# Loading the expert up weights from ScalarE's queue, one DMA per expert, in place of quarters from SyncE's queue

### Which function is being tuned?

```python
# attention: B, H, S, D = 4, 8, 768, 48
for t in range(S):
    y[:, :, t] = einsum('bhd,bhde->bhe', r_t, state + u * k_t v_t)
    state = w_t * state + k_t v_t
x = y.transpose(0, 2, 1, 3).reshape(3072, 384)
# soft experts: phi (384, 32), w1 (8, 384, 1024), w2 (8, 1024, 384)
logits = x @ phi
d = softmax(logits, axis=0); slot_input = (d.T @ x).reshape(8, 4, 384)
for e in range(8):
    slot_out[e] = relu(slot_input[e] @ w1[e]) @ w2[e]
x = softmax(logits, axis=1) @ slot_out.reshape(32, 384)
# feed-forward: w_in (384, 2048), w_out (2048, 384)
h = relu(x @ w_in)
return (h * h) @ w_out
```

### What was edited?

The quarters are given up: each expert's `w1` is one DMA of 1,536 KB. All eight are issued by ScalarE between its other instructions. In rounds 0, 1 and 2 one expert is issued after the copies that spread the decay products; in the last round three more are issued at the same place, after a wait for VectorE's second update of each stream, and the last two after the last copy of the top level, ahead of the copies of `k_tok`. SyncE's queue no longer carries `w1` and loses the waits that stood before those loads.

```diff
-        W1_PARTS = 4
-
-        def load_w1(eng, e, part):
-
-            at = slice(FF // W1_PARTS * part, FF // W1_PARTS * (part + 1))
-            eng.dma_start(w1_sb[:, e, :, at], w1_v[e][:, :, at]).then_inc(w1_loaded, 16)
+        def load_w1(eng, e0, e1):
+            for e in range(e0, e1):
+                eng.dma_start(w1_sb[:, e], w1_v[e]).then_inc(w1_loaded, 16)
...
-            def whole_nat(rd, s, e=NE):
+            def whole_nat(rd, s):
                 for x in (2, 0, 1):
                     for h in range(2):
                         next_nat(rd, s, x, h)
-                    if x < 2 and e < W1_EARLY:
-                        load_w1(sp, e, 2 * s + x)
...
             for rd in range(ROUNDS):
-                if rd == ROUNDS - 1:
-                    sp.wait_ge(t_full, t_use[rd, 1, 1, 1] + 1)
-                    for s in range(2):
-                        sp.wait_ge(level_mm[s], 6 * rd + 1)
-                        sp.wait_ge(updated[s], 6 * rd + 1)
-                        sp.wait_ge(y_mm[s], rd - 1)
-                    for e in range(W1_EARLY, NE - 2):
-                        for part in range(W1_PARTS):
-                            load_w1(sp, e, part)
...
                 for s in range(2):
-                    whole_nat(rd + 2, s, rd)
+                    whole_nat(rd + 2, s)
...
-            sp.wait_ge(w_pair, 6 * (ROUNDS - 1))
-            for s in range(2):
-                sp.wait_ge(y_mm[s], ROUNDS - 1)
-                sp.wait_ge(w_spread[s], ROUNDS - 1)
-            for e in range(NE - 2, NE):
-                for part in range(W1_PARTS):
-                    load_w1(sp, e, part)
...
             pe.wait_ge(slot_ready, 1)
-            pe.wait_ge(w1_loaded, 16 * W1_PARTS * NE)
+            pe.wait_ge(w1_loaded, 16 * NE)
...
                 for s in range(2):
                     spread_w(rd, s)
+                if rd < W1_EARLY:
+                    load_w1(act, rd, rd + 1)
+                if rd == ROUNDS - 1:
+                    for s in range(2):
+                        act.wait_ge(updated[s], 6 * rd + 2)
+                    load_w1(act, W1_EARLY, NE - 2)
...
                 top_level_out(rd, 1)
                 if ahead:
                     widen(rd + 1, 1, 1)
+                if rd == ROUNDS - 1:
+                    load_w1(act, NE - 2, NE)
```

### What does the profiler show before the change?

The page is one execution under the profiler, slowest core; times in us unless marked ns, Lnnn a source line. Parts: engine busy times, 40 slices in busy tenths (PEclk is TensorE's granted clock), DMA queues, the critical chain, the costliest instruction groups (busy, mean ns, idle before and its releaser), DMA issues.

```text
span 545.2 us, 18788 instructions
## 1 busy us (share of the span) xinstructions
PE 483.3 (89%) x7850; PEld 423.2 (78%) x7850; DVE 334.7 (61%) x583; ACT 332.6 (61%) x689; POOL 13.7 (3%) x21
## 2 busy tenths in 40 slices
PE   5868979798979798778798789999999999999996
PEld 3657768677867676777334289999999999999996
DVE  8687878786878788644441276555555555555552
ACT  4777686867777778353213276656565656565653
POOL 9000000000000000000000000000000000000000
PEclk9998999998999999789899979999999999999999
DMA  8775484846362624862999430101010101010101
GB/s 168 131 166 118 95 199 79 203 84 112 63 111 57 110 47 121 274 190 60 315 400 373 173 115 1 45 1 44 1 44 2 43 0 44 0 44 0 44 1 43
DMA packets 129388, 56.24 MB, mean 103 GB/s; under 512 B 103328, under 2 KB 128928, under 8 KB 128928
## 3 DMA queue, kind: packets, MB, share of 16 engines
q1 hardware_dynamic: 126112, 54.53, 38.1%
q10 hardware_dynamic: 3200, 0.59, 0.6%
HBM read 50.38 MB, written 4.72 MB: 101 GB/s over the span
## 4 chain that ended last, share of the span: by engine, by line
PE 74%; ACT 13%; issue 7%; DVE 3%; SPq 1%; ACTq 1%; DMA 0%; DVEq 0%
PE bank L730 12%; PE bank L732 12%; PE bank L731 12%; PE lbank L474 5%; ACT wide L825 5%; PE ybank L508 5%; PE bank L720 4%; PE ybank L524 4%; PE tbank L425 4%; PE lbank L491 3%; PE bank L669 2%; PE bank L646 2%; PE tbank L438 2%; ACT wl L766 2%; PE ybank L455 1%
## 5 line engine op out<-in xcount | busy, mean ns | idle before, releaser
L730 PE MATMUL bank<-wo_high,h_high 128*128 128x384 f32 x384 | 129.4, 337 | 1.6 <-DVE h_low L1228 1.4
L731 PE MATMUL bank<-wo_low,h_high 128*128 128x384 f32 x384 | 128.9, 336 | 0.0
L732 PE MATMUL bank<-wo_high,h_low 128*128 128x384 f32 x384 | 128.9, 336 | 0.0
L974 ACT ACTIVATE h_relu<-bank 128x384 f32<-128x384 f32 x128 | 62.9, 491 | 74.2 <-PE bank L720 73.7
L1226 DVE CAST h_high<-h_sq 128x384 fp32r<-128x384 f32 x128 | 46.0, 359 | 96.4 <-PE bank L732 87.7
L1062 DVE TENSOR_TENSOR rk<-rk,wl 112x768 f32<-112x768 f32 x80 | 76.2, 952 | 37.2 <-PE lbank L474 24.6
L730 PEld LDWEIGHTS bank<-wo_high,h_high 128*128 128x128 f32 x384 | 72.6, 189 | 3.0 <-issue 2.5
L1228 DVE TENSOR_TENSOR h_low<-h_sq,h_high 128x384 fp32r<-128x384 f32 x128 | 71.5, 558 | 4.4
L731 PEld LDWEIGHTS bank<-wo_low,h_high 128*128 128x128 f32 x384 | 72.5, 189 | 0.0
L732 PEld LDWEIGHTS bank<-wo_high,h_low 128*128 128x128 f32 x384 | 72.5, 189 | 0.0
L978 ACT ACTIVATE h_sq<-h_relu 128x384 f32<-128x384 f32 x128 | 67.4, 527 | 4.1
(11 more groups left out here) (123 smaller groups left out, 517.5 us busy)
## 6 DMA issues: line engine op xcount, KB each, us to landing
w_sb<-in_moe_w_dram SPq DMA_DIRECT2D x32, 384.0 KB, 5.3
w_hi<-in_moe_w_dram SPq DMA_DIRECT2D x16, 384.0 KB, 9.0
v_tok<-in_v_dram SPq DMA_DIRECT2D x32, 144.0 KB, 3.0
w_lo<-in_moe_w_dram SPq DMA_DIRECT2D x1, 4608.0 KB, 16.4
out_dram<-o_sb SPq DMA_DIRECT2D x8, 576.0 KB, 3.0
nat<-in_r_dram SPq DMA_DIRECT2D x62, 72.0 KB, 2.5
nat<-in_k_dram SPq DMA_DIRECT2D x62, 72.0 KB, 2.7
nat<-in_w_dram SPq DMA_DIRECT2D x60, 72.0 KB, 2.5
```

The costliest lines, as they stand in the source:

```text
L730: nc.tensor.matmul(acc, hi, wo_high[:, fb, :], start=(fb == 0), stop=False)
L731: nc.tensor.matmul(acc, hi, wo_low[:, fb, :], start=False, stop=False)
L732: last = nc.tensor.matmul(acc, lo, wo_high[:, fb, :], start=False, stop=(fb == NF - 1))
L974: nc.scalar.activation(h_relu[fb % 2][:], h_bank[fb % 2][:, 0:GT * P], ACT.Relu).then_inc(relu_done, 1)
```

### How long did it take before?

| | |
|---|---|
| profiled execution | 547.0 us, span 545.2 us |
| PE busy (TensorE matmuls) | 483.3 us, 89% of the span |
| DVE busy (VectorE) | 334.7 us, 61% |
| ACT busy (ScalarE) | 332.6 us, 61% |
| chain that ended last | PE 74%, ACT 13%, issue 7%, DVE 3% |
| loads of `w1` | 32 issues of 384 KB on SyncE's queue, median 5.3 us to landing |
| DMA over the span | 56.24 MB, mean 103 GB/s |

### What happened to the run time?

The kernel now needs 1.1% more time.

The kernel after took 551.29 us (median of four executions, 550.23 to 552.9), beside 545.18 us for the kernel before. The ratio is 1.0109, with a 95% interval of 1.0074 to 1.0145: 1.1% slower, about 6 us. The ratios in this document are the ones on record with their intervals; the quotient of the two medians can differ from them by some 0.3%.

What follows compares the result with a forecast made beforehand. Loads arrive in time and cost only by disturbing TensorE's short matmuls, dependent on ScalarE and VectorE. Terms -5 + 3.5 + 1 + 1.5 = +1 us gave 546.5 us, range 541 to 553 us.

Steps and rivals of the forecast that it cites:

- likeliest case: Whole kernel: time within 0.5% of the kernel before, chance 0.40; faster by over 0.5% had 0.25, slower 0.35.
- The early loads, allowed 1.5 us: Rounds 0 to 2: 0.5 us of ScalarE per whole load, and 1.5 MB in one 4 us stretch; +1.5 us in all.
- The last round, -5 + 3.5 us: Last round: stall and low clock at 219 to 227 us vanish (-5 us), largely return from 231 us (+3.5 us).
- Two issues ahead of the copy of `k_tok`, +1 us: End of attention stage: last two issues on ScalarE delay the chain's `k_tok` copy, 0.49 us each, +1 us.
- The opposite case, ScalarE held because its queue is full, 552 us: Later issues on ScalarE: a full queue holds it (1.83 us at most for one issue before), giving about 552 us.

### Why was the prediction right in its range and wrong in its likeliest case?

The prediction gave 546.5 us with a range of 541 to 553 us and held no change for the likeliest case (0.40, against 0.35 for slower). The time was 551.3 us: inside the range, but 1.1% slower. That the range held is owed to its width of 12 us; the sum itself was off by about 5 us.

**The main cause.** Three whole loads of 1.5 MB are issued in rounds 0 to 2 just before TensorE runs through its densest small matmuls, and under the second and third of them the packet that brings its next instructions comes late. With these three loads alone changed, the kernel was slower by a ratio of 1.0078 (1.0049 to 1.0108), some 4.3 us of the 6. In the third of these rounds the instruction packet moved 5.25 us after the spreading copies instead of 3.00 us, TensorE stood for 2.94 us instead of 0.60 us in the middle of a loop that has no wait, and then worked at a granted clock of 0.57 over four microseconds where it had been 1.00. In the round before, it stood for 2.60 us instead of 0.81 us, and at 0.50 for six microseconds. With all three moved to the start of the next round, 14 to 17 us later, and the rest of the change kept, the loss was gone (0.9994, 0.9957 to 1.0031). With half of their bytes moved there the ratio was 1.0036 (1.0006 to 1.0066).

**The early loads, allowed 1.5 us: the term that was mis-sized.** The mechanism was named, four spread quarters becoming one stretch of 4 us, but only for its length. Half a microsecond of ScalarE was charged for each issue, which didn't occur, and nothing for a stall, although the stall of 2.30 us in the last round was counted at full price. What was missed is that TensorE already stopped for 0.60 and 0.81 us in this very loop with no burst near: it runs out of instructions there anyway, so a later packet lengthens the stop. Measured: 4.3 us with these loads alone changed, and about 6 us between the whole change and the same with these loads elsewhere.

**The last round, -5 + 3.5 us: the trade gained nothing.** The prediction took away 5 us for the stall (2.3 us) and the low clock (2.8 us) at 219 to 227 us, and gave back 3.5 us for their return at 231 to 250 us. In the profiled pair the stretch between the spreading copies of rounds 6 and 7, freed of its burst, became 3.56 us shorter (28.44 to 24.88 us). The stop of 2.30 us was gone and TensorE's busy time fell by 2.64 us (22.98 to 20.34 us), near the two terms; but its waits for ScalarE's widened copies grew from 1.3 to 2.7 us and took part of it back. The stretch that took the burst became 3.34 us longer, with stops of 1.23 and 2.21 us where there had been 0.87 and 0.84 us, and a granted clock of 0.50 up to 241 us. With the last-round loads alone moved, the first stretch gained only 1.30 us: the stop was gone, but the clock fell to 0.50 from 221 to 225 us all the same, with no bulk load moving. So the low clock, the larger half of the 5 us, was charged to the burst without showing that the burst brings it. In all, that kernel measured 1.0023 (0.9993 to 1.0053), some 1.3 us slower, where the terms of the last round, the +1 us below included, came to -0.5 us.

**Two issues ahead of the copy of `k_tok`, +1 us: not seen.** They lay under ScalarE's copies, and the copy of `k_tok` started at 239.05 us, directly behind the copy before it. The 1 us was added as if an issue and a copy exclude each other.

**The opposite case, ScalarE held because its queue is full, 552 us: not what happened, but real.** The time of the kernel after came near that figure for another reason. With every expert cut in four and the quarters issued together, ScalarE waited 9.59 and 6.79 us behind its own issues and the kernel took 559.7 us. What differs is the number of issues at once: ten quarters (3,840 KB) took 9.32 us to issue, three whole loads (4,608 KB) 2.73 us (0.37, 1.09 and 1.27 us).

**Form and queue were not the cause.** Quarters in 1 KB packets issued back to back in the same place stopped TensorE for 2.80 and 2.63 us, as whole loads in 4 KB packets did. ScalarE's queue carried whole loads at no cost that shows once they stood elsewhere.

**What stays open.** That the late packet stops TensorE is read from its time and from the stop inside a loop without waits, at the same record in every kernel; the request for the packet isn't in the trace, so what holds it back wasn't shown. The Trainium skill, "DMA: Bandwidth & Descriptors", section "Queues, rings and completion order", says that each DMA engine takes turns between the queues that have work. By that rule a packet should pass between those of a load, and in the last rounds of both kernels it did: it moved at 218.5 to 219.0 us and at 234.0 to 234.5 us, in the middle of the bursts, though late there too, with TensorE out of instructions or nearly so (it restarted at 221.34 and 236.50 us). In rounds 1 and 2 it moved only as the load ran out, so the rule alone doesn't give the delay. Nor is it settled when the clock falls: with half loads it stayed at 1.00 after a stop of 2.19 us and fell to 0.50 after one of 1.38 us, and it fell near 220 us with no stop for issue at all. The profiled kernel after also lost 1.1 us between the logits and the first matmul with `w1` (18.8 us instead of 17.7, granted clock 0.82 instead of 0.90), which no run took apart.

### What carries over to other kernels?

A bulk load that nobody waits for is not free: it can delay the instructions of the engine that matters. Look in the profile for stops marked "issue" inside an unbroken loop, read when the instruction packets move, and put large loads behind such a place or cut them and spread them; here moving the same three loads by 14 to 17 us took away a loss of 4 to 6 us. Many small issues together on an engine that also computes are worse than few large ones, because the engine waits for its own issues at about the pace of the data. And a spell of low clock beside a burst is not yet the burst's doing: look whether it is there in a run without the burst.

### What did the runs show of the hardware?

- An instruction packet of 16 KB moved 2.2 to 2.9 us ahead of TensorE's restart in the eight stops of rounds 1 and 2 that were read (reckoned from the middle of half a microsecond), with a burst near or not. The stops of one round come at the same record of TensorE in every kernel, with 256 records to a packet between them.
- A single issue of 1.5 MB on ScalarE took 0.37 us and ran beside its copies without a gap; a third one in close order took 1.27 us. Issues of 384 KB in close order took up to 1.97 us each and made it wait.
- Near these stops the granted clock was at the lower level for some three to ten microseconds, and once, after 2.19 us, it did not fall at all; once it was at the lower level for some six microseconds with no stop for issue and no bulk load near.
